# A rewritten opening for a causal convolution and two feed-forward layers on one core

**Trace summary.** The page is one execution under the profiler, slowest core; times in us unless marked ns, Lnnn a source line. Parts: engine busy times, 40 slices in busy tenths (PEclk is TensorE's granted clock), DMA queues, the critical chain, the costliest instruction groups (busy, mean ns, idle before and its releaser), DMA issues.

```text
span 2273.7 us, 60952 instructions
## 1 busy us (share of the span) xinstructions
PE 2258.1 (99%) x25632; PEld 2197.9 (97%) x25632; DVE 1687.4 (74%) x1796; ACT 1221.0 (54%) x1456; POOL 28.7 (1%) x29
## 2 busy tenths in 40 slices
PE   8999999999999999999999999999999999999999
PEld 6899999999999999999999999999999999999999
DVE  7877777777777777777778777777777777777755
ACT  5555555555555555555555555555555555555544
POOL 5000000000000000000000000000000000000000
PEclk9999999999999999999999999999999999999999
DMA  6201011010111110110101101011111111010010
GB/s 158 44 18 33 16 32 32 23 25 18 31 32 28 20 25 23 32 32 16 32 16 32 32 16 32 16 32 32 24 24 21 27 32 32 16 32 18 22 25 15
DMA packets 310847, 66.56 MB, mean 29 GB/s; under 512 B 271904, under 2 KB 308768, under 8 KB 310816
## 3 DMA queue, kind: packets, MB, share of 16 engines
q1 hardware_dynamic: 310816, 66.10, 13.9%
HBM read 40.89 MB, written 25.17 MB: 29 GB/s over the span
## 4 chain that ended last, share of the span: by engine, by line
PE 98%; DVE 1%; SPq 1%; ACT 0%; issue 0%; DMA 0%; DVEq 0%
PE py L504 27%; PE py L498 19%; PE ph L387 19%; PE ph L400 16%; PE ph L389 6%; PE ph L402 5%; PE py L496 2%; PE py L506 1%; PE py L501 0%; SPq L229 0%; DVE g L758 0%; PE py L493 0%; DMA x_squares<-in_x 0%; PE py L414 0%; DVE g_lo L767 0%
## 5 line engine op out<-in xcount | busy, mean ns | idle before, releaser
L498 PE MATMUL py<-wout,g_hi 64*128 64x384 f32 x4096 | 1180.7, 354 | 0.0
L504 PE MATMUL py<-wout,g_hi 64*128 64x384 f32 x3968 | 1153.9, 355 | 0.0
L506 PE MATMUL py<-wout,g_lo 64*128 64x192 f32 x4096 | 1011.2, 247 | 0.0
L496 PE MATMUL py<-wout,g_lo 64*128 64x192 f32 x3968 | 983.3, 248 | 0.0
L582 ACT ACTIVATE act<-ph 128x1024 f32<-128x1024 f32 x512 | 520.3, 1016 | 679.5 <-PE ph L402 664.9
L506 PEld LDWEIGHTS py<-wout,g_lo 64*128 64x128 f32 x4096 | 765.3, 187 | 2.5
L498 PEld LDWEIGHTS py<-wout,g_hi 64*128 64x128 f32 x4096 | 753.9, 184 | 2.5
L496 PEld LDWEIGHTS py<-wout,g_lo 64*128 64x128 f32 x3968 | 743.6, 187 | 0.5 <-DVE g_lo L767 0.2
L504 PEld LDWEIGHTS py<-wout,g_hi 64*128 64x128 f32 x3968 | 731.5, 184 | 0.1
L767 DVE TENSOR_TENSOR g_lo<-g,g_hi 128x1024 fp32r<-128x1024 f32 x512 | 625.3, 1221 | 126.2 <-ACT g_hi L576 122.8
L760 DVE SCALAR_TENSOR_TENSOR g<-ph,act 128x1024 f32<-128x1024 f32 x256 | 312.4, 1220 | 217.5 <-ACT act L582 217.5
(11 more groups left out here) (108 smaller groups left out, 3532.1 us busy)
## 6 DMA issues: line engine op xcount, KB each, us to landing
x_squares<-in_x SPq DMA_DIRECT2D x256, 64.0 KB, 2.2
raw_in<-mid_dram SPq DMA_DIRECT2D x248, 64.0 KB, 2.3
mid_dram<-mid SPq DMA_DIRECT2D x32, 384.0 KB, 2.6
out_y<-raw_out SPq DMA_DIRECT2D x31, 384.0 KB, 2.7
raw_out<-in_moe_w_out SPq DMA_DIRECT2D x8, 384.0 KB, 5.1
raw_in<-in_moe_w_in SPq DMA_DIRECT2D x8, 256.0 KB, 3.6
raw_in<-in_moe_w_in SPq DMA_DIRECT2D x16, 128.0 KB, 3.9
conv<-mid_dram SPq DMA_DIRECT2D x8, 64.0 KB, 2.3
```

What stands on the lines that cost most here:

```text
L496: nc.tensor.matmul(py[:, c_1, 0:channels], g_lo[high, s, toks_1], w[high, f, 0:channels], start=False, stop=False)
L498: nc.tensor.matmul(py[:, c_0, 0:2 * channels], g_hi[low, s, toks_0], w[low, f, :], start=start, stop=False)
L504: mm_1 = nc.tensor.matmul(py[:, c_1, 0:2 * channels], g_hi[high, s, toks_1], w[high, f, :], start=False, stop=stop)
L506: mm_0 = nc.tensor.matmul(py[:, c_0, 0:channels], g_lo[low, s, toks_0], w[low, f, 0:channels], start=False, stop=stop)
```

**Timings so far.**

| what | value |
|---|---|
| median of 3 runs | 2274.36 us (2274.15 to 2274.83) |
| the profiled execution | 2275.48 us, its span 2273.7 us |
| TensorE matmuls busy | 2258.1 us (99%) |
| TensorE weight loads busy | 2197.9 us (97%) |
| VectorE busy | 1687.4 us (74%) |
| ScalarE busy | 1221.0 us (54%) |
| GpSimd busy | 28.7 us (1%) |
| granted TensorE clock, mean | 0.999 |
| granted TensorE clock, 20 to 25 us | 0.75 |
| granted TensorE clock, 25 to 30 us | 0.91 |

**Reference program.**

```python
def _attn_ref(x, weight):                 # x (4, 4096, 192), weight (8, 7)
    w = softmax(weight, axis=-1)          # 8 heads, 24 channels each, 7 taps
    x_pad = np.concatenate([zeros(B, K - 1, D), x], axis=1)
    x_unf = x_pad[:, idx, :].reshape(B, S, K, H, group)
    return np.einsum('hk,bskhg->bshg', w, x_unf).reshape(B, S, D)

def _moe_ref(x, w_in, w_out):             # (16384, 192), (192, 2048), (2048, 192)
    h = x @ w_in
    return (h - np.tanh(h)) @ w_out

def _moe2_ref(x, w_in, w_out):
    h = np.maximum(x @ w_in, 0.0)
    return h * h @ w_out

def reference(...):
    return _moe2_ref(_moe_ref(_attn_ref(x, weight).reshape(B * S, D), ...), ...)
```

**Patch.**

`conv_rest` and the first two hidden steps get new waits and a new order; small products on constants are added ahead; tile 1's loads, its convolution and the steps 2 to 7 of tile 0 are put in another order.

```diff
-        early_main, early_rest = (py[:, 0], py[:, 2]), (py[:, 1], py[:, 3])
+        early_main, early_rest = py[:, 0], (py[:, 1], py[:, 3])
-        second_steps = (5, 6, steps, steps + 2)
+        second_steps = (steps - 1, steps, steps + 2, steps + 4)
 # SyncE
             load_x(0)
             load_weights(0)
-            load_weights(1)
-            load_x(1)
+            sp.wait_ge(x_turned, 2)
+            load_x_rest(1)
+            load_w_in(sp, 1)
+            load_x_main(1)
+            load_w_out(1)
 # GpSimd, quarter 0 (quarter 1 now goes the way of 2 and 3: copy, then subtraction)
-                if n < 2:
-                    pool.wait_ge(first_hi, 2 * (n + 1))
+                if n == 0:
+                    pool.wait_ge(first_hi, 1)
+                    nc.gpsimd.tensor_tensor(wi[:, 1, cols], raw_in[:, b, 0], wi[:, 0, cols].bitcast(F32),
+                                            ALU.subtract).then_inc(first_lo, 1)
+                    pool.wait_ge(first_hi, 2)
+                    nc.gpsimd.tensor_tensor(wi[:, 3, cols], raw_in[:, b, 1], wi[:, 2, cols].bitcast(F32),
+                                            ALU.subtract).then_inc(weights_ready[0], 1)
 # TensorE
             def conv_rest(t):
-                pe.wait_ge(x_copied, (2, 6)[t])
-                pe.wait_ge(x_turned, 2 * t + 2)
+                pe.wait_ge(x_copied, (2, 4)[t])
+                pe.wait_ge(x_turned, (2, 3)[t])
             def first_of_hidden():
-                pe.wait_ge(weights_ready[0], 1)
-                pe.wait_ge(in_split, 1)
+                pe.wait_ge(first_lo, 1)
+                pe.wait_ge(in_rounded, 1)
                 ...
+                    for i, (part, moving) in enumerate(main[:2]):
                 ...
+                pe.wait_ge(in_split, 1)
+                part, moving = main[2]
                 ...
+                pe.wait_ge(weights_ready[0], 1)
                 pe.wait_ge(in_split, 2)
             def out_of_hidden(...):
-                    if isinstance(n, int) and n == 0 and i == 1:
-                        pe.wait_ge(conv_step, 2 * (taps - 1))
+            def keep_running(view, times):
+                for _ in range(times):
+                    nc.tensor.matmul(early_rest[0][:, 0:P], view, view, start=True, stop=True)
+
             pe.wait_ge(head_of_ready, 5)
+            keep_running(head_of[:, 0, :], 2)
             pe.wait_ge(taps_step, 6)
             ...
             mm.then_inc(taps_spread, 1)
+            pe.wait_ge(square_ready, 5)
+            keep_running(square, 9)
 # ScalarE
-            copy_x(0)
-            first_weights(0)
+            copy_first_x()
+            first_weights()
             round_in_main(0)
             copy_early_rest(0)
             round_in_rest(0)
-            first_weights(1)
-            copy_x_main(1)
-            copy_x_rest(1)
+            copy_second_rest()
             for j in range(2):
                 nonlinear(0, j, j)
-            for j in range(2):
-                round_g(0, j, j)
+            round_g(0, 0, 0)
             copy_early_rest(1)
-            for j in range(2, steps):
-                if j == 7:
+            round_g(0, 1, 1)
+            for two in range(2, steps, 2):
+                if two == 6:
                     sc.wait_ge(h_ready, 2 * steps)
                     round_in(1)
-                nonlinear(0, j, j)
-                if j in second_steps:
-                    round_second_weights(second_steps.index(j))
-                round_g(0, j, j)
+                for j in (two, two + 1):
+                    nonlinear(0, j, j)
+                if two == 2:
+                    copy_second_main()
+                for j in (two, two + 1):
+                    round_g(0, j, j)
+            round_second_weights(0)
 # VectorE
             turn_x(0, 0)
+            conv_steps(0, range(1))
             turn_x(0, 1)
-            conv_steps(0, range(taps - 1))
-            low_main(0, early_main[0], in_rounded, in_split, 0)
+            conv_steps(0, range(1, taps - 1))
+            low_main(0, early_main, in_rounded, in_split, 0)
             sum_early_rest(0)
             low_rest(0, conv[:, 1], in_rounded, in_split, 0)
-            turn_x(1, 0)
             turn_x(1, 1)
-            conv_steps(1, range(3))
             for j in range(2):
                 make_g(0, j, j)
-            for j in range(2):
-                low_g(j, j)
+            low_g(0, 0)
             sum_early_rest(1)
-            conv_steps(1, range(3, 6))
-            for j in range(2, steps):
-                if j == 7:
+            low_g(1, 1)
+            turn_x(1, 0)
+            for two in range(2, steps, 2):
+                if two == 6:
                     low_operands(0, conv, in_rounded, in_split, 1)
-                if j < 4:
+                for j in (two, two + 1):
                     ve.wait_ge(g_lo_ready, j - 1)
-                make_g(0, j, j)
-                if j in second_steps:
-                    low_second_weights(second_steps.index(j))
-                low_g(j, j)
+                    make_g(0, j, j)
+                for j in (two, two + 1):
+                    low_g(j, j)
+                if two < 6:
+                    conv_steps(1, range(3 * (two // 2 - 1), 3 * (two // 2)))
+            low_second_weights(0)
```

More of the change, by code:

```diff
@@ L153, in conv_ffn_ffn @@
         first_hi = sem("first_hi")
+        first_lo = sem("first_lo")
         weights_ready = [sem(f"weights{n}_ready") for n in (1, 2)]
@@ L239, in _, with load_x_main, load_x_rest @@
         def _(sp):
+            def load_x_main(t):
+                for k in range(P // SQUARE):
+                    load_square(sp, t, 0, k, k * SQUARE)
+            def load_x_rest(t):
+                for k in range(P // SQUARE):
+                    load_square(sp, t, 1, k, P + (k * SQUARE) % REST)
             def load_x(t):
@@ L242, in load_x @@
                     sp.wait_ge(x_turned, 2 * t)
[L243 to L246, removed]
+                load_x_main(t)
+                load_x_rest(t)
             def load_weights(n):
-                w_out, q, b = (w_out_1, w_out_2)[n // quarters], n % quarters, n % 2
                 before = W_PARTS * ((n - 2) % quarters)
@@ L255, in load_weights, with load_w_out @@
                     sp.wait_ge(weights_ready[(n - 2) // quarters], before + 2)
+                load_w_out(n)
+            def load_w_out(n):
+                w_out, q, b = (w_out_1, w_out_2)[n // quarters], n % quarters, n % 2
                 rows = w_out[q * q_cols:(q + 1) * q_cols, :].rearrange("(c p) d -> p c d", p=P)
@@ L354, in _ @@
                     pool.wait_ge(part_hi, copies)
-                nc.gpsimd.tensor_tensor(wi[:, 1:4:2, cols], raw_in[:, b], wi[:, 0:4:2, cols].bitcast(F32),
-                                        ALU.subtract).then_inc(weights_ready[0], 1)
+                    nc.gpsimd.tensor_tensor(wi[:, 1:4:2, cols], raw_in[:, b], wi[:, 0:4:2, cols].bitcast(F32),
+                                            ALU.subtract).then_inc(weights_ready[0], 1)
                 pool.wait_ge(raw_out_loaded[b], DMA * (n // 2 + 1))
@@ L423, in first_of_hidden @@
             def first_of_hidden():
-                pe.wait_ge(weights_ready[0], 1)
-                pe.wait_ge(in_split, 1)
+                pe.wait_ge(first_lo, 1)
+                pe.wait_ge(in_rounded, 1)
                 w, main, rest = win[0], pieces(0)[:3], pieces(0)[3:]
                 for j in range(2):
[L430 to L434, removed]
+                    for i, (part, moving) in enumerate(main[:2]):
+                        nc.tensor.matmul(ph[:, j, 0], w[low, part, columns(j, 0)], moving[0],
+                                         start=i == 0, stop=False)
+                        nc.tensor.matmul(ph[:, j, 1], w[high, part, columns(j, 1)], moving[1],
+                                         start=i == 0, stop=False)
+                pe.wait_ge(in_split, 1)
+                part, moving = main[2]
+                for j in range(2):
+                    mm_0 = nc.tensor.matmul(ph[:, j, 0], w[low, part, columns(j, 0)], moving[0],
+                                            start=False, stop=False)
+                    mm_1 = nc.tensor.matmul(ph[:, j, 1], w[high, part, columns(j, 1)], moving[1],
+                                            start=False, stop=False)
                     mm_0.then_inc(h_half, 1)
@@ L598, in early, with copy_halo @@
                 return isinstance(t, int) and t < 2
-            def copy_x_main(t):
+            def copy_halo(t, part):
                 slot = t % per_seq
[L602 to L607, removed]
-                sc.wait_ge(x_turned, 2 * t + 1)
-                nc.scalar.activation(early_main[t] if early(t) else conv[:, 0], x_turn[:, 0, halo:halo + TILE], ACT.Copy,
-                                     scale=taps_of[:, 0, halo:taps]).then_inc(x_copied, 1)
@@ L612, in copy_x_rest @@
[L612 to L616, removed]
-                sc.wait_ge(x_turned, 2 * t + 2)
```

(56 more changed lines are left out.)

**Forecast.** TensorE, busy 99% of the span, was taken as the bound; only idle or low-clock time could be won. The terms 4.5 + 1.4 - 0.9 = 5.0 us gave 2269.4 us, range 2266.5 to 2272.5.

**Effect.** Slower: a run takes 5.2% more time than it did.

| | before | after |
|---|---|---|
| median | 2274.53 us (2274.15 to 2274.83, 4 runs) | 2391.26 us (2389.66 to 2394.41, 4 runs) |
| ratio | 1 | 1.0515, 95% interval 1.0502 to 1.0529 |
| span of the profiled execution | 2273.7 us | 2389.9 us |
| mean granted TensorE clock | 0.999 | 0.984 |

The account below looks back on a forecast made before the run.

Parts of the forecast that it names:

- win of 4.5 us: Opening, tile 0: hidden step 2 ready near 24.9 us instead of 29.98, 5.1 us won, less 0.6 us for weight quarter 1.
- The first hidden steps: Opening: started on half of the rounded weights, they were to end near 18.0 us instead of 19.3.
- The second convolution: Opening: the second tile's rest convolution, to follow at full clock, one pair every 0.43 us, about 3.0 us, to 21.0.
- the late second weight quarter: Opening: weight quarter 1 loads behind four x squares and GpSimd does all its rounding; 0.6 us taken off the win.
- The wait of 1.4 us for the second tile's rest operand: Before steps 6 and 7: splitting the second input's operands earlier should remove the wait for a_rest, 1.4 us won.
- What was to be given back later: Round 1, step 4: one more second-layer quarter, some 2 us of VectorE, delays g and costs TensorE about 0.9 us.
- The crowded round 1: Round 1: the added second-layer quarter beside the mid transposes costs about 0.9 us; 2 us in the strongest way to slower.

**Why the prediction was wrong.**

**The main cause** is the place of the loop's code. The prediction counted the opening and round 1 and took the 29 rounds of the loop as untouched ("its work hardly changes, so only time in which it idles or runs at the lower clock can be won"). That step failed. The 11 small products on constants are 44 instructions in TensorE's program ahead of the loop. With its code 44 instructions later, the loop no longer runs from what the engine holds: code is fetched again in every round, 239 instruction packets between 190 and 2150 us where the kernel before has none. The kernel before, unchanged except for 44 TensorE instructions that only wait on a semaphore long reached, took 2389.5 us, with 278 instruction packets. With 176 such instructions it took 2274.4 us, with 26. The changed kernel with those 176 took 2273.0 us instead of 2391.3. The loss is therefore 118.3 us by placement, and nothing of it comes from the opening's new order.

That the fault lies in the loop's last instructions reaching one more block of 256 is the reading that fits all six kernels and the packets, but no run moved the boundary alone.

**How 118 us come about.** 278 packets less the 26 of the straight run are 252, and that is 9 blocks in each of 28 jumps back. Each jump stops TensorE for 2.8 us (77.6 us in 28 waits). That it waits there for the first block of the loop is inferred from the packets of that round. After 22 of the 28 stops the granted clock falls to 1.2 GHz: a mean of 0.68 over the 5.4 us that begin 0.4 us ahead of the first product, which is 3.4 us at half speed, or 1.7 us lost. After the other 6 it stays at 1.00, and why is open. 22 times 1.7 us are 38 us, which is also what the mean clock of 0.984 gives over the span of 2390 us. Together 77.6 + 38 = 115.6 us of the 118.3 are accounted for, about 2.8 us a jump idle and 1.4 us by the clock.

The Trainium skill, "Runtime: NRT & Kernel Launch", section "Instruction fetch mechanics", says that code is refilled in 16 KiB blocks of 256 instructions and that a taken branch to a target outside the current window of two pages forces a fetch before execution goes on. The trace of the changed kernel agrees with the block and with the stop, with packets of 16,384 bytes and 2.8 us at each jump; the window of two pages does not hold for the kernel before, whose loop is 6.5 blocks long and jumped back without a fetch. The Trainium skill, "Advanced Engine Details and Errata", section "ISA Cache", gives TensorE 128 KB; an estimate from that figure is 8 blocks. With 9 blocks fetched a round that fits a loop over 8 blocks and one more fetched ahead, where 7 and one ahead stay. The same section says that there are only 2 cache lines; the kernel before jumped back 28 times over 1653 instructions of loop without a fetch, so for TensorE the measurement decides against 2.

How far ahead the engine fetches, and at which exact instruction the boundary lies, was not tried: by the count of the built program a loop that ends at instruction 4025 (2372 + 1653) is on the good side, and one that ends at 4069 (2416 + 1653) on the bad one.

**The kernel before was not as slow in its opening as the forecast took it.** The forecast measured its win of 4.5 us against one execution, in which the clock was said to fall in the gap ahead of the second convolution. It fell a little later, in that convolution: the granted clock is 1.00 from 20 to 22 us and 0.58 from 22 to 25 us. Most executions do not have this fall. Of 25 later runs of the kernel before, none has a mean granted clock below 1.000 and their spans are 2272.0 to 2273.2 us; the profiled one has 0.999 and 2273.7 us. In the two runs that add only waiting instructions to the kernel before, the clock stays at 1.00 in the opening, and the tanh of hidden step 2 comes at 27.98 us (44 of them) and 27.38 us (176) instead of 29.98. From the first tanh to this one it takes 6.95 us in both, and 8.65 us in the profiled execution. So 2.0 to 2.6 us of the forecast win, 1.7 us of it by the clock, were not there to be won in a usual execution.

**The forecast of the opening, point by point**, read from the changed kernel with the loop put right by 176 waiting instructions and set against the same profiled execution:

- The first hidden steps were to end near 18.0 us instead of 19.3: they end at 18.7. The VectorE subtraction for the rest operand took 2.24 us while GpSimd was at work on the weights.
- The second convolution was to follow at once at full clock: it begins at 18.53 us, 0.59 us a product. Right. It was to take seven pairs, 3.0 us; the records show eight starts, one every 0.43 us, so 3.4 us. Hidden step 2 then took 3.5 us instead of 3.9, which evens this out by luck.
- The tanh of hidden step 2 was to come 4.5 us earlier than 29.98 us, after 0.6 us for the late second weight quarter: it came at 25.46 us, 4.5 us earlier. No wait for the weights shows, so the 0.6 us taken off for them made up for the later end of the first steps: the sum is right and the reason is not.
- The wait of 1.4 us for the second tile's rest operand was to go: it is gone.
- What was to be given back later, 0.9 us in round 1, was mis-sized, and partly the wrong place. TensorE waited 3.9 us for g in five places, where before it was 0.8 us in one. The row of VectorE ahead of the first of them, and its next three convolution steps:

```profile
29.28 4.60 DVE L826 TENSOR_TENSOR g_lo<-g,g_hi 128x1024 fp32r<-128x1024 f32 x2 [0.33 <-ACT g_hi L616]
33.81 5.55 DVE L866 SCALAR_TENSOR_TENSOR conv<-x_turn,taps_of,conv 128x512 f32<-128x512 f32 x3
39.28 2.34 DVE L817 TENSOR_TENSOR g<-ph,act 128x1024 f32<-128x1024 f32 x2
...
43.96 2.32 DVE L866 SCALAR_TENSOR_TENSOR conv<-x_turn,taps_of,conv 128x512 f32<-128x512 f32 x3
...
48.55 2.35 DVE L817 TENSOR_TENSOR g<-ph,act 128x1024 f32<-128x1024 f32 x2
```

The same three convolution steps take 5.55 us while GpSimd splits weights (until 41 us) and 2.32 us after it. With steps in pairs this stands ahead of both g of steps 4 and 5, and TensorE waits for the first of them at 40.5 us. At 50.0 us it waits for g of step 6 (the row at 48.55), which now stands behind the splitting of the second input's operands, from 47.05 us on. The crowded round 1 then brings waits at 60.8, 80.1 and 89.9 us, 2.6 us in all where 0.9 us was forecast:

```profile
40.54 0.50 PE L406 MATMUL ph<-a_hi,win 64*128 64x512 f32 x1 [0.92 <-DVE g L817]
...
50.03 0.47 PE L406 MATMUL ph<-a_hi,win 64*128 64x512 f32 x1 [0.40 <-DVE g L817]
...
60.80 0.49 PE L406 MATMUL ph<-a_hi,win 64*128 64x512 f32 x1 [0.59 <-DVE g L817]
...
80.09 0.50 PE L406 MATMUL ph<-a_hi,win 64*128 64x512 f32 x1 [1.22 <-DVE g L817]
...
89.90 0.50 PE L406 MATMUL ph<-a_hi,win 64*128 64x512 f32 x1 [0.76 <-DVE g L817]
```

The sum with the measured terms is 4.5 + 1.4 + 0.8 - 3.9 = 2.8 us. The spans of the two profiled executions differ by 2.7 us (2273.7 and 2271.0), the medians by 1.5 us. Against the kernel before with the same 176 waiting instructions, which ran at full clock, the sum is 1.9 us to hidden step 2, 1.5 us for the wait for the rest operand, 1.6 us for g and 0.7 us for the convolution that it waited for, less 3.9: 1.8 us. Those two spans differ by 1.8 us (2272.8 and 2271.0), the medians by 1.4 us. So even with the loop in place the forecast of 5 us was too high, by the waits for g and by the fall of the clock that a usual execution does not have. That the changed order of steps and the second-layer quarter at step 4 of round 1 cause these waits is read from the trace; neither was undone alone.

**What to carry to other kernels.**

A loop has a cost that no line of it shows: where its code falls. When a change ahead of a loop moves the time of the whole span, compare the count of instruction packets first, then look for a wait on "issue" once a round. Instructions that only wait on a reached semaphore, put in the round ahead of the loop, shift a loop's code at no cost that could be measured, and so tell placement from everything else. How many are needed depends on where the loop stands: 44 of them slowed the kernel before by 115 us, and 176 left it as it was.

A profile is one execution. Before a stretch of low clock in it is counted as time to be won, the mean granted clock and the span of the other runs say whether they have it too.

**What the runs showed of the hardware.**

- TensorE ran a loop of 1653 instructions 29 times from one load of its code (25 instruction packets in the whole run, none between 190 and 2150 us), and with the loop 44 instructions later it fetched 9 blocks of 16,384 bytes in each of the 28 rounds that follow a jump back.
- A product of plain float32 operands leaves two LDWEIGHTS and two MATMUL records: 11 products added 22 of each. A product of rounded operands leaves one of each, so by its records the plain one takes twice the code.
- A stop of 2.5 to 3.1 us at a jump was followed by 3.4 us at 1.2 GHz in 22 of 28 cases (mean granted clock 0.68 over the stretch of 5.4 us, 30 products in it instead of 47), and by no fall in the other 6.
- The kernel before showed a fall of the clock in its opening in its profiled execution (0.58 from 22 to 25 us), and a mean granted clock of 1.000 in 25 other runs.
- Three convolution steps of VectorE took 5.55 us while GpSimd split weights, and 2.32 us after it.
